# One activation function on ScalarE in place of a sigmoid and a product, a GpSimd drain one pair earlier, and a later start of one remainder

**Profile.** One profiled execution on the slowest core, in us unless ns is written; L12 is line 12 of the kernel. 1 busy time (PEld: TensorE's weight loads), 2 busy tenths in 40 slices (PEclk: granted clock), 3 DMA queues, 4 the chain that ended last, 5 costly groups with the idle time before them and its releaser, 6 DMA issues. The chain is left out here.

```text
span 1397.8 us, 27959 instructions
## 1 busy us (share of the span) xinstructions
PE 1366.3 (98%) x9379; PEld 1230.3 (88%) x9380; DVE 1124.0 (80%) x1922; ACT 461.0 (33%) x681; POOL 662.9 (47%) x519
## 2 busy tenths in 40 slices
PE   8999999999999999999999999999989999999998
PEld 4666678778888888887999999999989999999998
DVE  4888559989999999885977777778797777777874
ACT  3887400240001021112444343444453333333331
POOL 2466707798612872407777667776531011101111
PEclk9999999999999999999999999999999999999999
DMA  9994765887733773545555455454773434333330
GB/s 352 372 352 152 250 182 121 235 259 188 209 87 105 218 219 91 127 100 183 141 137 126 131 135 135 114 142 121 237 244 126 136 120 147 123 123 132 130 133 38
DMA packets 296479, 233.28 MB, mean 167 GB/s; under 512 B 173656, under 2 KB 256984, under 8 KB 288864
## 3 DMA queue, kind: packets, MB, share of 16 engines
q1 hardware_dynamic: 261424, 154.88, 38.3%
q10 hardware_dynamic: 26736, 58.65, 12.8%
q0 software_dynamic: 8256, 18.96, 3.6%
HBM read 145.01 MB, written 87.42 MB: 166 GB/s over the span
## 5 line engine op out<-in xcount | busy, mean ns | idle before, releaser
L866 PE MATMUL ps<-wf,xf 128*128 128x256 f32 x3024 | 365.2, 284 | 4.5 <-DVE xf L2044 4.3
L866 PEld LDWEIGHTS ps<-wf,xf 128*128 128x128 f32 x3024 | 364.6, 193 | 5.1 <-ACT cb L1448 4.2
L866 PE MATMUL ps<-xf,wf 128*128 128x256 f32 x2646 | 319.3, 283 | 0.1
L866 PEld LDWEIGHTS ps<-xf,wf 128*128 128x128 f32 x2646 | 318.3, 192 | 0.3 <-ACT cb L1393 0.3
L866 PE MATMUL ps<-weights,hT 128*128 (+1 forms) x1032 | 241.5, 390 | 1.9 <-DVE hT L1925 1.5
L866 PEld LDWEIGHTS ps<-weights,hT 128*128 128x128 f32 x1032 | 193.5, 188 | 43.1 <-issue 2.9
L2354 POOL DMA_INDIRECT out<-o_sb,tok_u x36 | 39.3, 1093 | 315.7 <-DVE o_sb L2094 265.5
L2186 POOL TENSOR_TENSOR weights<-stage,weights 128x1024 fp32r<-128x1024 f32 x56 | 132.5, 2398 | 103.2 <-ACT weights L1281 103.2
L1281 ACT CAST weights<-stage 128x1024 fp32r<-128x1024 f32 x56 | 57.9, 1051 | 358.9 <-PE ps L866 184.1
L1867 DVE STREAM_TRANSPOSE ps<-ps 32x128 f32<-32x128 f32 x512 | 169.7, 331 | 6.6
L866 PE MATMUL ps<-weights,xT 128*128 (+1 forms) x624 | 151.8, 398 | 5.3 <-DVE xT L1811 2.2
(11 more groups left out here) (245 smaller groups left out, 1814.2 us busy)
## 6 DMA issues: line engine op xcount, KB each, us to landing
g_rows<-h SPq DMA_DIRECT2D x144, 256.0 KB, 2.7
raw<-g_rows SPq DMA_DIRECT2D x36, 1024.0 KB, 4.9
stage<-w ACTq DMA_DIRECT2D x53, 512.0 KB, 4.5
w_forms<-fm ACTq DMA_DIRECT2D x16, 896.0 KB, 5.2
y_rows<-y_sb SPq DMA_DIRECT2D x43, 256.0 KB
x_in<-x_rows SPq DMA_DIRECT2D x164, 64.0 KB
wf_f<-w_forms SPq DMA_DIRECT2D x11, 896.0 KB, 7.0
q_sb<-qT SPq DMA_DIRECT2D x8, 1152.0 KB, 9.3
```

What stands on the lines that cost most here:

```text
L866: mm = pe.matmul(o, left(a_), right(b_), start=first and n == 0, stop=last and n == 2)
```

**Starting point.**

| what | value |
|---|---|
| time, median of 3 (lowest, highest) | 1401.17 us (1400.06, 1404.16) |
| the profiled execution, its span | 1399.66 us, 1397.8 us |
| mean granted TensorE clock | 0.995 |
| busy TensorE, VectorE, GpSimd, ScalarE | 98%, 80%, 47%, 33% |
| TensorE in 800 to 1000 us (first row of products) | busy 200.00 us, 1672 matmuls |
| TensorE in 1100 to 1300 us (second row) | busy 200.00 us, 1671 matmuls |
| TensorE in 640 to 680 us and 1000 to 1100 us | busy 38.47 of 40 us, 95.38 of 100 us |
| matmuls in 1000 to 1100 us, granted clock | 777, 0.98 |
| ScalarE sigmoids (L1400, L1407), 72 each | mean 633 and 634 ns |
| GpSimd products (L2339, L2333), 65 and 72 | mean 1681 and 1435 ns |
| VectorE products (L2008), 7 | mean 1223 ns |
| VectorE remainders of x (L1974), 36 | mean 1209 ns |
| the last two scatters | start at 1393.18 and 1394.44 us, 0.96 us each |

**Reference program.**

```python
def _moe2_ref(x, w_in, w_out) -> np.ndarray:      # x 4608x512, w_in 512x2048, w_out 2048x512
    h = x @ w_in
    g = h * (1.0 / (1.0 + np.exp(-h)))
    return (g @ w_out).astype(np.float32)
```

**Patch.** ScalarE applies Silu to `h23` and `h01` in place. The `sg` buffers, the GpSimd and VectorE products and the semaphores between them go. GpSimd's `drain` stands before the scatters of step 16 (of 0 to 17) instead of step 17. GpSimd's remainder of w_in block 1 waits for the x remainders of the first group. GpSimd's list loses the products; its `scale` calls and remainders keep their order.

```diff
-            def sig_23(m, i):
+            def silu_23(m, i):
                 act.wait_ge(c23_done, m + 1)
-                if past(m, 1):
-                    act.wait_ge(g23_done, m)
-                act.activation(sg23, h23[i % 2], ACT.Sigmoid).then_inc(sig23_done, 1)
+                act.activation(h23[i % 2], h23[i % 2], ACT.Silu).then_inc(g23_done, 1)
...
-            def sig_01(m, i):
+            def silu_01(m, i):
                 act.wait_ge(c01_done, m + 1)
-                if past(m, 1):
-                    act.wait_ge(g01_done, m)
-                act.activation(sg01, h01[i % 2], ACT.Sigmoid).then_inc(sig01_done, 1)
+                act.activation(h01[i % 2], h01[i % 2], ACT.Silu).then_inc(g01_done, 1)
...
-            act.activation(act_warm, act_warm, ACT.Sigmoid)
+            act.activation(act_warm, act_warm, ACT.Silu)
...
-                    if past(m, 1) and not past(g, 1):
-                        gate_23(m - 1, (i - 1) % NPR)          # VectorE
...
             def scatter_out(n, par):
-                if n == NSB - 1:
+                if n == NSB - 2:
                     pool.drain()
...
             lo_w(0, 0)
             pool.wait_ge(gate_moved, 16 * 5)
+            pool.wait_ge(x_lo, 2)
             lo_w(0, 1)
             scale(2, 0)
             scale(2, 1)
...
             lo_w(0, 5)
             scale(3, 0)
-            gate_01(0)
             lo_w(0, 6)
-            gate_01(1)
             scale(3, 1)
-            gate_01(2)
             lo_w(0, 7)
-            for m in range(3, 7):
-                if m == 6:
-                    for j in range(2):
-                        scale(4, j)
-                gate_01(m)
+            for j in range(2):
+                scale(4, j)
             lo_w(1, 0)
-            for m in range(7, NPR * (NGRP - 1)):
-                if m % NPR in (1, 5) and 2 * (m // NPR) + 3 + m % NPR // 4 < 2 * NGRP:
-                    for j in range(2):
-                        scale(2 * (m // NPR) + 3 + m % NPR // 4, j)
-                gate_23(m)
-                gate_01(m)
-            for m in range(NPR * (NGRP - 1), NPR * NGRP):
-                gate_23(m)
-                gate_01(m)
+            for u in range(5, 2 * NGRP):
+                for j in range(2):
+                    scale(u, j)
```

More of the change, by code:

```diff
@@ L225, in attention_moe_mlp @@
         cb = y.put("cb", [P, 4, HW], F32)
-        sg01, sg23 = y.put("sg01", [P, 2 * HW], F32), y.put("sg23", [P, 2 * HW], F32)
         o = Shelf(nc, base, 16 * WLEN, SLOT * NPR)
@@ L330, in attention_moe_mlp @@
         first_kept, u_step, c23_done, c01_done = sem("first_kept"), sem("u_step"), sem("c23_done"), sem("c01_done")
-        sig01_done, sig23_done, g01_done, g23_done = (
-            sem("sig01_done"), sem("sig23_done"), sem("g01_done"), sem("g23_done"))
+        g01_done, g23_done = sem("g01_done"), sem("g23_done")
         g01_out = [sem(f"g01_out{n}") for n in range(2)]
@@ L1414, in group @@
                         keep_p1(m)
-                        sig_23(m - 1, (i - 1) % NPR)
+                        silu_23(m - 1, (i - 1) % NPR)
                     else:
                         if past(m, 1):
-                            sig_23(m - 1, (i - 1) % NPR)
+                            silu_23(m - 1, (i - 1) % NPR)
                         keep_p1(m)
                     if past(m, 1):
-                        sig_01(m - 1, (i - 1) % NPR)
+                        silu_01(m - 1, (i - 1) % NPR)
                     if not past(g, 1) and i == 1:
@@ L1480, in _ @@
             hi_w(1, 6)
-            sig_23(m_last, NPR - 1)
+            silu_23(m_last, NPR - 1)
             hi_w(1, 7)
-            sig_01(m_last, NPR - 1)
+            silu_01(m_last, NPR - 1)
             hi_g_plain(1, 0)
@@ L2003, in add_23 @@
                 dve.tensor_tensor(halves(h01[i % 2]), halves(bank[3 * (i % 2)]), cb[:, 0:2, :], ALU.add).then_inc(c01_done, 1)
-            def gate_23(m, i):
-                dve.wait_ge(sig23_done, m + 1)
-                dve.tensor_tensor(h23[i % 2], h23[i % 2], sg23, ALU.mult).then_inc(g23_done, 1)
             def lo_w(k):
@@ L2327, in lo_w @@
                     lo.then_inc(pool_step if n + 1 < len(PARTS) else wf_pool, 1)
[L2329 to L2339, removed]
             def scale(u, j):
```

**Estimate beforehand.** The prediction took TensorE as the bound where most of the change acts. Its terms, 1.6 + 2.3 + 0.5 + 0.9 = 5.3 us off 1401.2, part likely lost at the next wait, gave 1396.4 us, range 1393.0 to 1400.8 us.

**Outcome.** Run time went down by 0.87%.

| kernel | median, lowest, highest | ratio to the kernel before, 95% interval |
|---|---|---|
| before (4 runs) | 1402.0 us, 1400.06, 1404.16 | |
| changed (4 runs) | 1389.32 us, 1388.87, 1392.05 | 0.9913 [0.9893, 0.9933] |

The changed kernel is 12.7 us faster by the medians, 0.9%. The two profiled executions, spans of 1397.8 and 1387.3 us, differ by 10.5 us; that is what the rows can account for. The other 2.2 us are less than the spread of the kernel before (1400.06 to 1404.16 us in the runs of this table); its profiled execution, 1399.66 us, was faster than all of them.

The account below looks back on a forecast made before the run.

Parts of the forecast that it names:

- TensorE sets the end, so the products that go are worth nothing by themselves: Where most of the change acts, TensorE stays busy, so dropping 212 us of GpSimd and 8.6 us of VectorE products gains nothing.
- The end of the experts: VectorE's four remainders of x finish some 2.7 us earlier, so TensorE's waits for h_sb and xT should go: 1.6 us.
- The start of the second products: Of TensorE's 4.04 us wait for VectorE, a 1.17 us store wait and one addition's slowing come off: 2.3 us.
- Matmuls behind the gap: Behind TensorE's wait matmuls ran at 125 ns each against 119.6; a shorter gap may give another 0.5 us.
- The end: With the drain a step earlier the last pair of scatters starts sooner: up to 1.7 us, counted as 0.9 us.
- If Silu doesn't share its table with the copies: ScalarE reloads a table (1.3 us) several times per pair, copies come late at seams: about 1406 us; slower by over 0.3%: 0.05.

**Why the prediction named the right places and came out too small.**

The kernel took 1389.3 us where 1396.4 was forecast, 12.7 us less than before instead of 5. The profiled executions account for 10.5 us of it. "The seam" below is the place where TensorE passes from the first products of the second MLP to the second products.

The main cause of the measured gain is the activation. It took GpSimd's products away from beside VectorE in the last group of the first products, and VectorE then no longer reached the seam late. With the products put back alone, the two other parts kept, TensorE waited 4.5 us at the seam, and from the first product of the second MLP to the last matmul it took 7.9 us longer than in the changed kernel; the time was 1396.6 us, against 1399.3 for the kernel before in the same round.

- **"TensorE sets the end, so the products that go are worth nothing by themselves": held in the steady part only.** From 800 to 1000 us TensorE did 1672 matmuls before and 1672 after, though GpSimd was busy 136.8 us there before and 17.8 after. From 994 us on the products did cost something: they slowed VectorE's work for the seam, for which TensorE waited up to 1047 us. The forecast put all of this at nothing but for the last slowed operation.
- **The end of the experts, forecast 1.6 us: held, a little small.** VectorE's four remainders of x took 4.09 us instead of 7.56, and TensorE's waits of 0.29 and 1.27 us went. From one matmul group to the first product of the second MLP the stretch went from 27.36 to 25.41 us. With GpSimd's wait for the first x taken out again it was 27.46 us, with both waits back.
- **The start of the second products, forecast 2.3 of the 4.04 us wait: the step that failed.** It counted one wait of VectorE for a store (1.17 us) and one slowed addition (1.78 against 0.69 us), both read within 30 us of TensorE's wait, and took them as all that would come off. The whole wait went (0.20 us left), and the stretch from the first product of the second MLP to the matmul behind the wait shrank by 5.25 us. VectorE had been falling behind since 994 us, and without slack behind them the delays were carried on; the table gives them.
- **Matmuls behind the gap, forecast 0.5 us: mis-sized.** From the matmul behind the wait to the last one it took 344.40 us before and 342.96 after: 1.44 us. A row of the kernel before had it: 242 matmuls took 30.39 us, 125.6 ns each against 119.6, which is 1.45 us.
- **The end, counted at 0.9 of a possible 1.7 us: the mechanism held, the size was too small.** From the last matmul to the end it went from 6.18 to 4.58 us, 1.6 us. With the drain alone put back it was 6.20 us, so the drain is what held the scatters. The forecast had said that it didn't know this.
- **"If Silu doesn't share its table with the copies": it did not happen.** There is one table load of 1.28 us at the warm-up, as before, and the Silus took 633 and 634 ns, as the sigmoids. The Trainium skill says, page "ScalarE: Activation LUTs", section "Table sets: the hidden batching unit", that cheap functions such as copy are in every set; by that rule the reload rival falls, and the trace agrees, with no reload among 144 Silus and the copies between.

VectorE's lateness in the kernel before, against the changed kernel. Both are counted from the start of the same run of TensorE's matmuls (986.24 and 983.97 us):

| what made VectorE later | before | changed | late by then |
|---|---|---|---|
| two additions at 994 us | 1.11 and 1.78 us | 0.68 and 0.69 us | 1.5 us |
| two remainders of w_out at 1009 us | 5.05 us | 3.95 us | 2.6 us |
| wait for a store at 1024 us | 1.17 us | none | 3.7 us |
| three remainders of w_out at 1033 us | 6.40 us | 5.89 us | 4.1 us |
| an addition at 1039 us | 1.78 us | 0.69 us | 5.2 us |

So 4.1 of the 5.2 us are operations of VectorE slowed beside GpSimd's products, and 1.1 us is a store. The forecast had the third and the last line, and left out the other three, about 3 us. Late VectorE also held a copy of ScalarE before the seam, for which TensorE's weight load waited 0.27 us at 1016.7; the first products took 0.4 us longer before.

Each of the two ways was also tried alone:

1. *Slowed operations.* With products of the same size on buffers nobody uses, and the stores as early as in the changed kernel, TensorE waited 3.2 us, and from the first product to the last matmul it took 4.5 us longer than in the changed kernel.
2. *The longer way to the store.* With GpSimd only filling a buffer with zeros ahead of each store, VectorE's operations kept their length, but TensorE waited 2.8 us, and the same stretch was 4.1 us longer. VectorE waited 0.62 and 0.81 us for stores and 1.04 us for the last w_out block, whose load stood behind the stores in SyncE's list. With that load ahead of the stores the wait was 0.35 us and the stretch the changed kernel's to 0.2 us; but the two waits for stores were also down to 0.2 us in that execution, which the edit doesn't explain. How the cost divides between stores and load is open.

In the kernel before the late load cost nothing that can be seen. It was issued 3.7 us behind the start of the second products instead of 0.2, and ScalarE's cast of it ended at 1037.13 us, but VectorE's remainder of that block began at 1037.2, straight behind the two before it, as the chain of waits has it (start, length, what):

```profile
1032.87 4.33 DVE wf L2013 x2
1037.20 1.91 issue
```

In the kernel with the products put back VectorE waited 0.43 us for that cast. By these times a VectorE that wasn't late would have waited for a cast that came no earlier. The 4.5 and 4.1 us of the two trials are more than the 7.9 us with the products put back: each trial has a loss behind TensorE's wait in it, 1.5 us, and with the products put back there is one such loss, 2.2 us.

How far the slowing goes is read in the kernel before, where a product of GpSimd and two operations of VectorE meet. Timeline:

```profile
1032.79 6.40 DVE L2013 TENSOR_TENSOR wf<-wf_f,wf 128x1792 fp32r<-128x1792 f32 x3
...
1037.74 2.60 POOL L2333 TENSOR_TENSOR h<-h,sg 128x512 f32<-128x512 f32 x1 [4.32 <-ACT sg L1407]
```

The product starts at 1037.74 and ends at 1040.34, twice its usual 1.30 us; VectorE's remainder ran until 1039.1. VectorE's next addition starts at 1039.11 and takes 1.78 instead of 0.69 us; the product ran until 1040.34. By these lengths each waited for the other's end. Additions with one input in PSUM beside a product kept 0.69 us. The Trainium skill states this on the page "SBUF — State Buffer", section "Who interferes with whom": VectorE with two SBUF inputs contends with a GpSimd instruction that reads SBUF, "not with one that only writes it". The trace agrees on both counts: the pair of remainders took 4.80 us beside GpSimd's products of two SBUF inputs and 3.95 us beside its memsets.

Still open: 2.2 us of the 12.7 between the medians, which no trace shows; 0.26 us of the 2.21 before the first product of the second MLP lie before 631 us, where the change has nothing. Each stretch is read from one execution of each kernel, and where the same part of two kernels was alike the profiled executions still differed by up to 1.2 us.

**What to carry to other kernels.**

Where an engine is busy throughout in the steady state, the worth of a change lies at the seams between stages. Follow a late engine back from the wait until it was last on time, by aligning both its rows and the pace of the bounding engine, and count every slowed operation on the way, not only the nearest ones. Read the lists of the issuing engines too: a load that needs nothing from a store can still be as late as the store that stands ahead of it, and an input that comes late but just in time becomes the next wait once the engine that uses it is faster.

**What the runs showed of the hardware.**

- A wait of TensorE of 2.8 to 4.5 us cost another 1.4 to 2.2 us behind it, since the granted clock fell. In the kernel before, behind the wait of 4.04 us, it was 0.50 (1.2 GHz) from 1047.3 to 1050.3 us, with matmuls of up to 551 ns against a median of 283, and 1.00 (2.4 GHz) from 1051.3 on. Behind a wait of 4.5 us that ended at 1046.1 it was 0.50 up to 1051 us; behind a wait of 2.8 us that ended at 1040.2 it was 0.61 up to 1042 and 0.50 from there to 1044 us. Behind waits of 0.20 and 0.35 us it stayed at 1.00, and the same stretch took 342.96 and 342.95 us.
- Behind GpSimd's `drain` the next scatter started 10.44 us after the end of the one before, in both kernels with the drain there, 3.0 us behind the sum that it needed. With the drain a step earlier the last two scatters started 0.3 us behind their sums, and the scatter right behind the drain too: GpSimd had been idle for 17.52 us there, more than 10.44. Whether the drain takes that long, or holds the issue in another way, was not tried.
- Memsets by GpSimd (0.53 and 0.95 us) left VectorE's operations with two SBUF inputs at 3.95 us a pair; products of two SBUF inputs made the pair 4.80 to 5.05 us.
